# Issuing the Gram products of two heads alternately into two PSUM banks

## The chip, the cores and the metric

The kernel runs on one core of a Trainium2 chip. The metric is device time in microseconds (us) from start to end of one execution. The engines named below are PE (TensorE, the matrix engine; PEld is its loading of weights), DVE (VectorE), ACT (ScalarE), POOL (GpSimd) and SP (SyncE, which here issues all DMA transfers). PE writes only to PSUM, of which the kernel uses eight banks of 128 partitions by 512 floats; DVE and ACT carry results from there to SBUF.

## The reference

Three stages follow one another. The first is a delta-rule attention over 4 batches of 8 heads, 768 positions, head size 48; the other two are gated networks over the 3072 tokens.

```python
k_n = k / (np.linalg.norm(k, axis=-1, keepdims=True) + 1e-06)
for t in range(S):
    y[:, :, t] = einsum('bhd,bhde->bhe', q[:, :, t], state)
    v_old = einsum('bhde,bhd->bhe', state, kt)
    state = state + bt[:, :, :, None] * einsum('bhd,bhe->bhde', kt, vt - v_old)
...
x = attn_out as (3072, 384)
xn = x / sqrt(mean(x * x) + 1e-06) * rms_g
g = xn @ w_gate;  val = xn @ w_val                 # 384 -> 1536
x = (g * sigmoid(g) * val) @ w_out                 # 1536 -> 384
h = x @ w_in                                       # 384 -> 2048
out = (h * tanh(log1p(exp(h)))) @ w_out2           # 2048 -> 384
```

## The kernel before

The tokens are cut into 24 units of 128. Phase 1 (up to about 1075 us) does attention and the first network unit by unit; phase 2 does the second network in six tiles of 512 tokens. Within a unit the recurrence over 128 positions is solved in closed form: for each head a 128 by 128 matrix of products between keys (the Gram matrix) is formed, and the inverse of one plus its strictly upper part is built in seven levels.

Phase 1 is a software pipeline written as slots. In the slot of unit c the network of unit c, the state chain of unit c+1 and the inversion of unit c+2 are interleaved: `slot` gives every step a place between 0 and 1 by its number in its stream, sorts all steps by place, and each engine then issues its part of the steps in that order. An engine does its instructions strictly in its written order and waits on semaphores where a step needs another engine's result. The slots of units 2 to 19 are a loop of 9 turns with two slots each, in which the inversions of units 4 to 21 lie; the others are written out, with the inversions of units 0 to 3 and of 22 and 23. The two slots ahead of unit 0, in which units 0 and 1 are inverted, also split the weights of the first network (lines 717 and 946), and PE has a filler product (line 1112) after each inversion step there.

The inversion's steps are listed at line 108: KT and BT (transposes of the keys and of the weighted keys, line 1059), GA0 to GA3 (Gram products, line 1070), then P, T and Z of the levels, each in halves a and b of four heads. Step number i writes PSUM bank i mod 2, so GA0 and GA2 write bank 0, and GA1 and GA3 write bank 1. The eight heads lie in four pairs; of a pair, one head's 48 rows are on partitions 0 to 63 and the other's on 64 to 127. GA0 takes the lower heads of pairs 0 and 1, GA1 their upper heads, GA2 and GA3 the same of pairs 2 and 3. Each step is two matmuls of 64 rows by 256 columns, one per pair, and a float32 matmul stands in the trace as two records, so a step is 4 records and a unit has 16.

What follows each step: DVE masks the bank's 512 columns into `NA` (line 872, one instruction a step, in the order GA0 to GA3). Between the instruction of GA0 and that of GA1, DVE has the Z of the state chain (line 895). A step may write its bank only when the step two before it has left that bank. POOL waits for the `NA` of GA1 and then masks level 1 of half a into `Noff` (line 602); it waits for the `NA` of GA3 and then does level 1 of half b, level 2 of a, level 2 of b, and so on. PE's step P at level 2 (line 1096) needs those of level 2. The products of the first network (line 1191: three of 512 columns for each block of 128 rows) stand between the steps and are called a piece here.

Of the kernel before, what the change touches and what calls it, by code (L numbers as in the profile page):

```python
# [30 lines left out]
P = 128  # L31
# [75 lines left out]
def inversion_steps():  # L107
    steps = ["KT", "BT", "GA0", "GA1", "GA2", "GA3", "P1a", "P1b"]
    for level in range(2, LEVELS + 1):
        kinds = "PTZ" if level < LEVELS else "PZ"  # L110
        steps += [f"{kind}{level}{half}" for kind in kinds for half in "ab"]
    return steps


INV = inversion_steps()
# [45 lines left out]
def build(nc, k_tok, v_tok, beta_tok, q_col, w_gate, w_val, w_out, rms_g, w2_in, w2_out, consts, consts16, out_col, x2_col):  # L161
# [10 lines left out]
    DP = 64  # L172
    KT = DM // P
# [9 lines left out]
    with ExitStack() as ctx:  # L183
        def sb(stack, name, shape, dt):
            return stack.enter_context(nc.sbuf_tensor(name, shape, dt))

        def sem(name):
            return ctx.enter_context(nc.semaphore(name))
# [14 lines left out]
        knT = sb(a, "knT", [P, PAIRS, P], F32)  # L203
        bqT = sb(a, "bqT", [P, 2, PAIRS, 2, P], F32)
# [58 lines left out]
        mm = sb(b, "mm", [P, 2, TILE], F32)  # L263
# [6 lines left out]
        X = bank[0:2]  # L270
# [18 lines left out]
        s_imm = sem("s_imm")  # L289
# [54 lines left out]
        def iev(u, step): return u.count(len(INV_DVE), INV_DVE.index(step) + 1)  # L344
        def iea(u, step): return u.count(len(INV_ACT), INV_ACT.index(step) + 1)
        def pm(u, level, half): return u.count(2 * LEVELS, 2 * (level - 1) + half + 1)
# [8 lines left out]
        def columns(x, level, odd):  # L355


            w = 2 ** (level - 1)
            if len(x.shape) == 2:
                return x.rearrange("p (g j w) -> p g j w", j=2, w=w)[:, :, odd, :]  # L360
            return x.rearrange("p h (g j w) -> p h g j w", j=2, w=w)[:, :, :, odd, :]
# [5 lines left out]
        def wait_inv_out(eng, u, *steps):  # L367

            by_act = [INV_ACT.index(s) for s in steps if s in BY_ACT]
            by_dve = [INV_DVE.index(s) for s in steps if s not in BY_ACT]  # L370
            if by_act:
                eng.wait_ge(s_iea, iea(u, INV_ACT[max(by_act)]))
            if by_dve:
                eng.wait_ge(s_iev, iev(u, INV_DVE[max(by_dve)]))

        def loaded(eng, sems, u, per):

            n = u.c // 2 + 1
            eng.wait_ge(sems[u.par], n * per if u.turn is None else u.turn * per + n * per)
# [661 lines left out]
        def _(pe):  # L1041
# [6 lines left out]
            def inv(step, u):  # L1048
                i = INV.index(step)
                dst = X[i % 2]  # L1050

                out = [INV[i - 2]] if i >= 2 else []
                if i < 2 and u.back(1).exists():
                    wait_inv_out(pe, u.back(1), INV[i - 2])
                if step in ("KT", "BT"):
                    pe.wait_ge(s_prep, u.count(PREP_N, PREP_N))
                    src = kn[:, u.par, :, :] if step == "KT" else nbk[:, :, :]
                    for pair in range(PAIRS):
                        mm = nc.tensor.transpose(dst[:, pair * P:(pair + 1) * P],  # L1059
                                                 src[:, 2 * pair:2 * pair + 2, :].rearrange("p h d -> p (h d)"), ident[:, :])  # L1060
                elif step[:2] == "GA":

                    i, j = int(step[2]), int(step[2]) % 2
                    wait_inv_out(pe, u, "KT", "BT", *out)
                    if i == 0:
                        loaded(pe, s_q, u, 32)
                    rows = slice(j * DP, (j + 1) * DP)
                    for m in range(2):
                        pair = i // 2 * 2 + m
                        mm = nc.tensor.matmul(dst[:, 2 * P * m:2 * P * (m + 1)], knT[rows, pair, :],  # L1070
                                              bqT[rows, u.par, pair, :, :].rearrange("p w t -> p (w t)"), start=True, stop=True)
                else:
                    level, half = int(step[1]), "ab".index(step[-1])
                    ab = step[-1]
                    if step[0] == "P":
                        pe.wait_ge(s_pm, pm(u, level, half))
                        if level > 1:
                            out.append(f"{'P' if level == 2 else 'T'}{level - 1}{ab}")
                    elif step[0] == "T":
                        out.append(f"P{level}{ab}")  # L1080
                        if level == 2:
                            pe.wait_ge(s_tt1, u.count(HALVES, half + 1))
                        else:
                            out.append(f"Z{level - 1}{ab}")
                    elif level == LEVELS:
                        out += [f"P{level}{ab}", f"Z{level - 1}{ab}"]
                    wait_inv_out(pe, u, *out)
                    if u.turn is None and u.c == 0 and level > 1:
                        pe.wait_ge(s_eye, level - 1)
                    for h in range(half * HH, (half + 1) * HH):  # L1090
                        i = h % HH
                        half_to = dst[:, i * P // 2:(i + 1) * P // 2]
                        if step[0] == "P" and level == 1:
                            mm = nc.tensor.matmul(dst[:, i * P:(i + 1) * P], Noff[:, 1, h, :], ident16, start=True, stop=True)
                        elif step[0] == "P":
                            mm = nc.tensor.matmul(half_to, Noff[:, level % 2, h, :], columns(Tm[:, h, :], level, 0),  # L1096
                                                  start=True, stop=True)
                        elif step[0] == "T":
                            mm = nc.tensor.matmul(half_to, Tt[:, h, :], columns(Pm[:, level - 2, h, :], level, 0),  # L1099
                                                  start=True, stop=True)  # L1100
                        elif level < LEVELS:
                            mm = nc.tensor.matmul(half_to, Pm[:, level - 2, h, :], columns(Tt[:, h, :], level, 1),  # L1102
                                                  start=True, stop=True)
                        else:
                            mm = nc.tensor.matmul(dst[:, i * P:(i + 1) * P], Pm[:, level - 2, h, :], Tt[:, h, :],
                                                  start=True, stop=True)
                mm.then_inc(s_imm, 1)
                if u.turn is None and u.c < 2:


                    for _ in range(KEEP_WARM):
                        nc.tensor.matmul(psO[:, :], ident16, const16[:, 0:4, :].rearrange("p n c -> p (n c)"), start=True, stop=True)
# [105 lines left out]
            def weights(step, _):  # L1218
# [4 lines left out]
            pe.wait_ge(s_ready, 1)  # L1223
            pe.wait_ge(s_const, 48)
            phase1_slots(pe, {"prep": prep, "inv": inv, "chain": chain, "norm": norm, "xT": xT, "mlp": mlp, "x2": x2_out,
                              "weights": weights, "weights2": weights2}, 0.0, lambda: None)

# [84 lines left out]
```

## Time and profile before

| what | value |
|---|---|
| time, median of 3 runs (lowest, highest) | 1554.6 us (1554.14, 1565.43) |
| span of the profiled execution | 1552.8 us |
| PE busy, weight load busy | 93%, 72% |
| DVE, POOL, ACT busy | 74%, 47%, 45% |
| chain that ended last: PE, DVE, issue, POOL | 70%, 20%, 6%, 3% |
| mean granted clock of PE | 0.991 of full speed |

The profiled execution's own time is not given apart from its span; the span runs from the first to the last instruction, and the three timed runs lie 1.3 to 12.6 us above it. Times in the rows are us from the start of the span; a matmul's duration includes its way through the array, so matmuls that follow each other overlap in the rows, and it is the distance of their starts that counts.

### The profile page before, as it was taken

To read this page: it belongs to the slowest core of one execution; us is meant where nothing else is said; L and a number is where in the kernel's file an instruction comes from. 1 tells how busy PE (TensorE), PEld (TensorE's weight loads), DVE (VectorE), ACT (ScalarE), POOL (GpSimd) and SP (SyncE) were. 2 spreads that over 40 slices of the span, in tenths; PEclk is the share of its full clock that TensorE was granted. 3 is DMA by queue.
4 is the path that set the end of the run, shared out by engine and by line. 5 is a ranking of instruction groups with operands and counts; after the bars stand their busy time and mean duration, and the time that the engine had idled before them with its cause. 6 is when DMAs were issued, how large, how long until landed. Compare 5 with 4: busy or idle time off the path is not lost.

```text
span 1552.8 us, 30524 instructions
## 1 busy us (share of the span) xinstructions
PE 1448.1 (93%) x10164; PEld 1114.7 (72%) x10164; DVE 1143.2 (74%) x2194; ACT 704.9 (45%) x1481; POOL 735.7 (47%) x580
## 2 busy tenths in 40 slices
PE   5889999999999999999999999998789999999997
PEld 3557777777777777777777777787567666666765
DVE  6776666666666666666666666545999999999997
ACT  2343333333333333333333333335766666666665
POOL 4444334444444444334444444400666666666664
PEclk9899999999999999999999999999899999999999
DMA  3310000000000000000000000004000000000000
GB/s 102 111 48 22 21 7 22 20 20 20 20 20 20 15 20 20 20 5 20 20 20 20 20 20 11 7 25 174 21 21 21 21 21 21 21 21 21 1 21 21
DMA packets 40239, 42.98 MB, mean 28 GB/s; under 512 B 6000, under 2 KB 34288, under 8 KB 39792
## 3 DMA queue, kind: packets, MB, share of 16 engines
q1 hardware_dynamic: 40176, 42.15, 8.8%
q8 instruction: 38, 0.62, 0.2%
q14 instruction: 25, 0.20, 0.0%
HBM read 32.70 MB, written 9.44 MB: 27 GB/s over the span
## 4 chain that ended last, share of the span: by engine, by line
PE 70%; DVE 20%; issue 6%; POOL 3%; ACT 1%; DMA 0%; DVEq 0%; POOLq 0%; ACTq 0%
PE bank L1191 21%; PE bank L1213 11%; DVE g_lo L981 6%; PE bank L1070 5%; PE bank L1252 4%; DVE th L988 4%; DVE ww L999 4%; PE bank L1237 3%; DVE eh L1006 3%; PE bank L1130 3%; PE bank L1143 3%; POOL Noff L602 3%; PE bank L1096 2%; PE bank L1099 2%; PE bank L1203 2%
## 5 line engine op out<-in xcount | busy, mean ns | idle before, releaser
L602 POOL TENSOR_TENSOR Noff<-NA,const 128x512 f16<-128x512 f32 x336 | 402.5, 1220 | 364.9 <-PE bank L1096 210.4
L629 POOL TENSOR_TENSOR mm<-mm,rr 128x512 f32<-128x512 f32 x96 | 131.0, 1364 | 232.9 <-ACT rr L761 232.9
L659 ACT CAST Tm<-bank 128x256 f16<-128x256 f32 x240 | 89.4, 373 | 261.9 <-PE bank L1099 260.1
L888 DVE TENSOR_TENSOR Pm<-bank,ident 128x256 f16<-128x256 f32 x288 | 118.2, 417 | 121.3 <-PE bank L1096 120.2
L1252 PE MATMUL bank<-g_hi,w2o_hi 128*128 128x512 f32 x288 | 124.4, 432 | 46.2 <-DVE g_lo L981 45.1
L630 POOL TENSOR_TENSOR th<-ww,rr 128x512 f32<-128x512 f32 x96 | 166.5, 1734 | 0.0
L659 ACT CAST Tt<-bank 128x256 f16<-128x256 f32 x240 | 87.6, 375 | 113.8 <-PE bank L1102 113.3
L872 DVE TENSOR_TENSOR NA<-bank,const 128x512 f32<-128x512 f32 x96 | 64.3, 689 | 96.6 <-PE bank L1070 96.6
L1252 PEld LDWEIGHTS bank<-g_hi,w2o_hi 128*128 128x128 f32 x288 | 54.6, 190 | 94.5 <-DVE g_lo L981 85.7
L1213 PE MATMUL bank<-wo_hi,hT_hi 128*128 128x384 f32 x288 | 119.6, 415 | 0.9 <-DVE hT_lo L938 0.9
L578 POOL TENSOR_TENSOR nbk<-k_raw 128x384 f32<-128x384 f32 x24 | 19.9, 827 | 208.1 <-PE bank L1059 203.3
L981 DVE TENSOR_TENSOR g_lo<-gg,g_hi 128x512 fp32r<-128x512 f32 x96 | 117.0, 1218 | 1.6 <-ACT g_hi L750 1.4
L1252 PE MATMUL bank<-g_hi,w2o_lo 128*128 128x512 f32 x288 | 114.6, 398 | 0.0
L1252 PE MATMUL bank<-g_lo,w2o_hi 128*128 128x512 f32 x288 | 114.2, 397 | 0.0
L1237 PE MATMUL bank<-xt_hi,w2i_hi 128*128 128x512 f32 x288 | 112.8, 392 | 0.1
L1237 PE MATMUL bank<-xt_hi,w2i_lo 128*128 128x512 f32 x288 | 112.6, 391 | 0.0
L1237 PE MATMUL bank<-xt_lo,w2i_hi 128*128 128x512 f32 x288 | 112.2, 390 | 0.0
L750 ACT CAST g_hi<-gg 128x512 fp32r<-128x512 f32 x96 | 59.7, 622 | 102.4 <-DVE gg L992 102.4
L988 DVE SCALAR_TENSOR_TENSOR th<-mm,th 128x512 f32<-128x512 f32 x96 | 106.0, 1105 | 0.0
L1096 PE MATMUL bank<-Tm,Noff 128*128 128x64 f16 x1152 | 80.1, 196 | 25.2 <-POOL Noff L602 24.5
L1191 PE MATMUL bank<-wv_hi,xT_hi 128*128 128x512 f32 x216 | 103.3, 478 | 0.0
L1096 PEld LDWEIGHTS bank<-Tm,Noff 128*128 128x128 f16 x1152 | 52.0, 98 | 71.4 <-issue 24.5
(135 smaller groups left out, 3832.9 us busy)
## 6 DMA issues: line engine op xcount, KB each, us to landing
stage<-w_out SPq DMA_DIRECT2D x7, 768.0 KB, 4.8
k_raw<-k_tok SPq DMA_DIRECT2D x24, 192.0 KB, 2.7
v_raw<-v_tok SPq DMA_DIRECT2D x24, 192.0 KB, 2.5
bqT<-q_col SPq DMA_DIRECT2D x48, 96.0 KB, 2.3
x_col<-x2T SPq DMA_DIRECT2D x24, 192.0 KB, 2.1
xt_lo<-x_col SPq DMA_DIRECT2D x6, 768.0 KB, 4.4
out_col<-ot SPq DMA_DIRECT2D x6, 768.0 KB, 3.5
stage<-w_in SPq DMA_DIRECT2D x3, 1024.0 KB, 5.4
```

What stands on the lines that cost most here:

```text
L602: nc.gpsimd.tensor_tensor(Noff[:, level % 2, hs, :], NA[:, u.par, hs, 0, :], mask, ALU.mult).then_inc(s_pm, 1)
L629: nc.gpsimd.tensor_tensor(mm[:, p, :], mm[:, p, :], rr[:, p, :], ALU.mult).then_inc(s_th, 1)
L630: nc.gpsimd.tensor_tensor(th[:, p, :], ww[:, p, :], rr[:, p, :], ALU.mult).then_inc(s_th, 1)
L659: nc.scalar.copy(dst, src).then_inc(s_iea, 1)
L888: nc.vector.tensor_tensor(dst, half_columns(src, level), eye, ALU.add).then_inc(s_iev, 1)
L981: nc.vector.tensor_tensor(g_lo[:, x.f % 4, :], gg[:, x.f % 2, :], g_hi[:, x.f % 4, :].bitcast(F32), ALU.subtract).then_inc(s_glo, 1)
L988: nc.vector.scalar_tensor_tensor(th[:, p, :], mm[:, p, :], -2.0, th[:, p, :], ALU.add, ALU.mult).then_inc(s_nt, 1)
L1096: mm = nc.tensor.matmul(half_to, Noff[:, level % 2, h, :], columns(Tm[:, h, :], level, 0), start=True, stop=True)
L1191: mm = nc.tensor.matmul(out[:, :], x[:, k, :], w[:, k, cols], start=(k == 0 and n == 0), stop=(k == KT - 1 and n == 2))
L1213: mm = nc.tensor.matmul(psO[:, 0:DM], x[:, c % 2, f, :], w[:, FT * c + f, :], start=(c == 0 and f == 0 and n == 0), stop=(c == CH - 1 and ...
L1237: mm = nc.tensor.matmul(HB[x.f % 4][:, :], w[:, k, cols], xx[:, p, k, :], start=(k == 0 and n == 0), stop=(k == KT - 1 and n == 2))
L1252: mm = nc.tensor.matmul(O2[i][:, :], w[:, x.f, cols], g[:, x.f % 4, :], start=(x.f == 0 and n == 0), stop=(x.f == F2 - 1 and n == 2))
```

## The change

GA1 and GA3 issue nothing in their own places any more. GA0 issues its own products and those of GA1, alternately: lower head of pair 0 into bank 0, upper head of pair 0 into bank 1, then the same of pair 1; GA2 does so for pairs 2 and 3. The semaphore of the inversion still counts two steps: the first count is put on the last product of the lower heads, the second on the last of the upper heads. GA2 now waits until both banks have been evicted, where before GA2 waited for bank 0 and GA3 for bank 1. The fillers of line 1112 behind GA1 and GA3 fall away for units 0 and 1, four in all. DVE, ACT, POOL and SP have the same instructions in the same order.

```diff
                 elif step[:2] == "GA":
-
-                    i, j = int(step[2]), int(step[2]) % 2
-                    wait_inv_out(pe, u, "KT", "BT", *out)
-                    if i == 0:
+                    g = int(step[2])
+                    if g % 2:
+                        return
+                    prior = [INV[i - 2], INV[i - 1]]
+                    wait_inv_out(pe, u, "KT", "BT", *prior)
+                    if g == 0:
                         loaded(pe, s_q, u, 32)
-                    rows = slice(j * DP, (j + 1) * DP)
                     for m in range(2):
-                        pair = i // 2 * 2 + m
-                        mm = nc.tensor.matmul(dst[:, 2 * P * m:2 * P * (m + 1)], knT[rows, pair, :],
-                                              bqT[rows, u.par, pair, :, :].rearrange("p w t -> p (w t)"), start=True, stop=True)
+                        pair = g + m
+                        for j in range(2):
+                            rows = slice(j * DP, (j + 1) * DP)
+                            mm = nc.tensor.matmul(X[(i + j) % 2][:, 2 * P * m:2 * P * (m + 1)], knT[rows, pair, :],
+                                                  bqT[rows, u.par, pair, :, :].rearrange("p w t -> p (w t)"), start=True, stop=True)
+                            if m == 1 and j == 0:
+                                mm.then_inc(s_imm, 1)
```

On PE in the loop, from GA0 to GA3, the order before is this (a row is one instruction or several alike; the register rows prepare a wait):

```order
L1070 MATMUL bank<-bqT,knT 128x256 x2
...
L1191 MATMUL bank<-wg_hi,xT_hi 128x512
L1191 MATMUL bank<-wg_lo,xT_hi 128x512
L1191 MATMUL bank<-wg_hi,xT_lo 128x512
L1070 MATMUL bank<-bqT,knT 128x256 x2
L1191 MATMUL bank<-wv_hi,xT_hi 128x512
L1191 MATMUL bank<-wv_lo,xT_hi 128x512
L1191 MATMUL bank<-wv_hi,xT_lo 128x512
L374 REGISTER_ALU
L1070 MATMUL bank<-bqT,knT 128x256 x2
L374 REGISTER_ALU
L1070 MATMUL bank<-bqT,knT 128x256 x2
```

In the changed kernel, where a line's number is 3 to 5 higher, the same place on PE reads:

```order
L1073 MATMUL bank<-bqT,knT 128x256 x4
L1187 REGISTER_ALU
L1196 MATMUL bank<-wg_hi,xT_hi 128x512
L1196 MATMUL bank<-wg_lo,xT_hi 128x512
L1196 MATMUL bank<-wg_hi,xT_lo 128x512
L1196 MATMUL bank<-wv_hi,xT_hi 128x512
L1196 MATMUL bank<-wv_lo,xT_hi 128x512
L1196 MATMUL bank<-wv_hi,xT_lo 128x512
L374 REGISTER_ALU
L1073 MATMUL bank<-bqT,knT 128x256 x4
```

GA1 has moved up over one piece and stands with GA0; the two pieces now follow each other. GA2 and GA3 stood together before as well, each with a wait of its own; now they are one step with one wait.

On DVE in the loop nothing has moved; the order there, in both kernels, is:

```order
L864 COPY bqT<-bank 128x4x128 [waits s_cmm,s_imm]
L872 TENSOR_TENSOR NA<-bank,const 128x2x256 [waits s_pm,s_cmm,s_imm]
L895 TENSOR_TENSOR Z<-bank,beta_v 128x384 [waits s_pbv,s_cmm]
L872 TENSOR_TENSOR NA<-bank,const 128x2x256 [waits s_imm] x3
```

The `NA` of GA1, which PE's GA2 now waits for, stands behind Z.

## Rows read from the trace of the kernel before

**Rows 1.** Page, its first line.
```profile
span 1552.8 us, 30524 instructions
```

**Rows 2.** Chain of waits, 434 to 480 us: start us, us, what.
```profile
435.31 1.06 PE bank L1070 x4
...
444.20 1.34 POOL Noff L602
...
477.49 1.06 PE bank L1070 x4
```

**Rows 3.** Timeline of PE, 435 to 446 us: start, us, what [idle before <-releaser].
```profile
435.25 1.13 PE L1070 MATMUL bank<-bqT,knT 64*128 64x256 f32 x4
436.30 0.50 PE L1191 MATMUL bank<-wg_hi,xT_hi 128*128 128x512 f32 x1
436.64 0.39 PE L1191 MATMUL bank<-wg_lo,xT_hi 128*128 128x512 f32 x1
436.87 0.40 PE L1191 MATMUL bank<-wg_hi,xT_lo 128*128 128x512 f32 x1
437.20 1.13 PE L1070 MATMUL bank<-bqT,knT 64*128 64x256 f32 x4
...
438.83 0.40 PE L1191 MATMUL bank<-wv_hi,xT_lo 128*128 128x512 f32 x1
439.15 1.14 PE L1070 MATMUL bank<-bqT,knT 64*128 64x256 f32 x8
440.23 0.50 PE L1191 MATMUL bank<-wv_hi,xT_hi 128*128 128x512 f32 x1
...
445.65 0.29 PE L1096 MATMUL bank<-Tm,Noff 128*128 128x64 f16 x4 [1.00 <-POOL Noff L602]
```

**Rows 4.** Timeline of PE, 435.1 to 435.3, 436.2 to 436.4, 439.1 to 439.3 us.
```profile
435.25 0.48 PE L1070 MATMUL bank<-bqT,knT 64*128 64x256 f32 x1
...
436.00 0.38 PE L1070 MATMUL bank<-bqT,knT 64*128 64x256 f32 x1
...
439.15 0.49 PE L1070 MATMUL bank<-bqT,knT 64*128 64x256 f32 x2
```

**Rows 5.** Timeline of DVE, 436 to 442 us.
```profile
436.59 0.69 DVE L872 TENSOR_TENSOR NA<-bank,const 128x512 f32<-128x512 f32 x1 [2.02 <-PE bank L1070]
437.20 0.55 DVE L895 TENSOR_TENSOR Z<-bank,beta_v 128x384 f32<-128x384 f32 x1
438.36 0.69 DVE L872 TENSOR_TENSOR NA<-bank,const 128x512 f32<-128x512 f32 x1 [0.62 <-PE bank L1070]
440.32 1.29 DVE L872 TENSOR_TENSOR NA<-bank,const 128x512 f32<-128x512 f32 x2 [1.26 <-PE bank L1070]
```

**Rows 6.** Timeline of POOL, 436 to 447 us.
```profile
441.77 6.31 POOL L602 TENSOR_TENSOR Noff<-NA,const 128x512 f16<-128x512 f32 x5 [1.40 <-DVE NA L872]
```

**Rows 7.** Timeline of all engines, 99.5 to 102.2 us (unit 2).
```profile
99.76 0.55 DVE L895 TENSOR_TENSOR Z<-bank,beta_v 128x384 f32<-128x384 f32 x1
...
101.89 0.50 PE L1070 MATMUL bank<-bqT,knT 64*128 64x256 f32 x2
```

**Rows 8.** Timeline of all engines, 14.2 to 25 us (unit 0).
```profile
14.39 2.04 PE L1070 MATMUL bank<-bqT,knT 64*128 64x256 f32 x4 [0.40 <-issue]
...
16.47 0.69 DVE L872 TENSOR_TENSOR NA<-bank,const 128x512 f32<-128x512 f32 x1 [2.18 <-PE bank L1070]
...
17.08 0.68 DVE L946 TENSOR_TENSOR wg_lo<-stage,wg_hi 128x512 fp32r<-128x512 f32 x1
...
24.10 0.69 DVE L872 TENSOR_TENSOR NA<-bank,const 128x512 f32<-128x512 f32 x1 [1.85 <-PE bank L1070]
```

**Rows 9.** Timeline of DVE, 56.5 to 60.5 us (unit 1).
```profile
57.38 0.68 DVE L872 TENSOR_TENSOR NA<-bank,const 128x512 f32<-128x512 f32 x1
...
59.85 0.69 DVE L872 TENSOR_TENSOR NA<-bank,const 128x512 f32<-128x512 f32 x1 [0.69 <-PE bank L1070]
```

**Rows 10.** Busy time by stretch: us, PE, PEld, DVE, ACT, POOL, granted clock, DMA.
```profile
532.30:535.80 3.50, 3.50 (x24) 2.82 (x24) 1.64 (x3) 1.23 (x3) 2.34 (x3) 0.51 0.00 0
```

## The prediction

> **What bounds the kernel now.** I read the page first: the profiled execution spans 1552.8 us [rows 1], and PE is busy nearly throughout. Since only the inversion in phase 1 changes, the chain of waits comes next, for one slot in the middle of the loop. It goes from one unit's GA0 at 435.31 to the next unit's at 477.49, so a slot takes 42.18 us, and it runs on PE but for one place, a mask of POOL at 444.20 [rows 2]. The timeline of PE shows that place from the other side: PE stands idle 1.00 us ahead of the second half of step P2 at 445.65, and POOL's `Noff` ends it [rows 3]. What POOL does then begins at 441.77, when DVE's `NA` of GA3 is there, and goes on without a pause [rows 6]. So a slot has two stretches: from the start of GA2 to P2 it is set by GA2 and GA3, their two evictions, and three masks of POOL, while PE has about a microsecond to spare; everything else is PE's own work without gaps. **What the change is worth in a slot is how much earlier GA2 and GA3 are done.** Whatever moves their start moves POOL's masks, P2 and all that PE does behind P2.
>
> Now the Gram products themselves. GA0 alone takes from 435.25 to the start of the piece at 436.30, that is 1.05 us for 4 records. GA2 and GA3, adjacent on PE, take from 439.15 to 440.23, 1.08 us for 8 [rows 3]. Within 0.15 us of the first start there is one record in GA0, whose last starts at 436.00, 0.75 behind the first; but there are two in GA2 with GA3 [rows 4]: the two halves of the array already work side by side there, although all of GA2 is issued ahead of all of GA3. So the second pair has nothing to gain from alternating; the first pair, separated today by a piece, has one whole step to gain.
>
> **PE's side, part by part.** GA0 with GA1 should take the 1.08 us that GA2 with GA3 take, so the first piece behind them starts at 436.30 as now, within 0.03. GA1's step goes, and with it one change from full-height to half-height products and one back. In a piece the products start 0.34 and 0.23 apart [rows 3]; without GA1 the next piece joins on, and its three products start about 0.24 apart. The last product of the two pieces then starts at 436.87 + 3 x 0.24 = 437.59, and with the 0.32 us from such a start to GA2's (438.83 to 439.15) PE reaches GA2 at 437.91, against 439.15 now: 1.24 us earlier.
>
> **The added wait.** GA2 must now see GA1's bank evicted, not only GA0's. DVE's order there is `NA` of GA0 at 436.59, Z at 437.20, `NA` of GA1 at 438.36, the last after an idle 0.62 us that GA1's products end [rows 5]. With GA1 done beside GA0, that idle time goes. Two `NA` in a row take 1.29 us where one takes 0.69, so an instruction starts 0.09 ahead of its forerunner's end; the `NA` of GA1 starts at 437.20 + 0.55 - 0.09 = 437.66 and ends at 438.35. From its end to GA2's start I take 0.10: now the `NA` ends at 439.05 and GA2 starts at 439.15 [rows 3, 5], and from the end of POOL's mask (445.54) to P2 it is 0.11 [rows 2, 3]; the bounds are 0.05 and 0.15. So GA2 starts at 438.45, 0.70 us earlier than now, and PE stands idle 0.54 us ahead of it. Behind this wait on PE are GA2, a piece and the chain's products, and their readers on DVE, ACT and POOL, all moved up together; Z stays where it is, and its readers on PE, which come only behind the piece that starts at 440.23 today [rows 3], still find it there at 437.75.
>
> Here the limit is the eviction, not the array. The Trainium skill's page "TensorEngine Tiling (Array Packing)", section "PSUM Bottleneck", says that packing speeds up TensorE and not the evacuation of PSUM, so that the copies can become the bottleneck. By PE's side alone the unit would gain 1.24 us, by the evictions of the rows 0.70; the page speaks for the smaller, but what decides it are DVE's rows.
>
> **How often.** In the loop (units 4 to 21, 18 of them) it is 0.70. Units 2, 3, 22 and 23 are written out, and DVE's evictions begin sooner there: in unit 2 Z starts at 99.76, so the `NA` of GA1 would end at 99.76 + 0.46 + 0.69 = 100.91 and GA2 start at 101.01, where it starts at 101.89 now [rows 7]: 0.88 each. Unit 0 has the filler and a slow start: GA0 at 14.39, its `NA` at 16.47, a piece of the weight split at 17.08, and the `NA` of GA3 only at 24.10 [rows 8]. With the change the `NA` of GA1 follows the split at 17.68 and ends at 18.37, GA2 starts at 18.47, its eviction 2.08 later (as 16.47 - 14.39) at 20.55, that of GA3 0.60 later at 21.15: 2.95 earlier. That stretch is DVE's and POOL's serial work, so I count 2.9, with 0 and 3 as ends, since the weight splits could hold it back. In unit 1 the `NA` of GA1 at 57.38 already has DVE busy right up to it [rows 9]: GA2 could start at 58.16, the eviction of GA3 at 59.92, where it is at 59.85 now. I count -0.1. The four fillers lie within these two figures. SP's transfers have no step in the stretch that moves past them.
>
> **The sum.** 18 x 0.70 = 12.6, 4 x 0.88 = 3.5, with 2.9 and -0.1: 18.9 us. The span becomes 1552.8 - 18.9 = 1533.9. The median of the runs shown is 1554.6, 1.8 above the span, and is moved by as much: **1535.7 us**. With 0.05 more or less of latency in 22 units (1.1 us) and unit 0 between 0 and 3, this case alone runs from 1534 to 1540.
>
> Overlap need not be perfect for it. If, in alternating order, a record runs beside its neighbour only, the upper half ends one record (0.22 us) later; the evictions are behind Z anyway, the second `NA` 0.60 behind the first, and PE has 1.0 us to spare ahead of P2. Nothing in the sum changes.
>
> **The rivals.**
> - *PE sets the start of GA2 after all* (the `NA` of GA1 is done sooner than I think): 22 x 1.24 + 2.8 = 30.1, so 1524.5 us. Against it: DVE's order puts Z ahead.
> - *Issued alternately, the halves do not work side by side.* It is the change not doing what it says. With 8 records 0.22 apart, GA0 with GA1 end 0.8 later, PE reaches GA2 0.4 to 0.5 ahead of today, and the last eviction of the second pair, which starts 0.41 us behind the last record (as 438.36 behind 437.20 + 0.75), ends about 0.3 earlier than today: 22 x 0.3 = 6.6, so 1548 us. For it: no row shows alternation. Against it: two records start together in [rows 4] with three records of the lower half still ahead of the upper half's first.
> - *Slower: every change of half empties the array.* Going from full to half height costs 0.32 us from start to start. If each of the 8 records paid that, the first starts 7 x 0.32 = 2.24 ahead of the last; a group takes 2.24 + 0.30 and not 1.05, PE reaches GA2 at 439.40, 0.25 late, and the eviction of GA3 ends 2.24 + 0.41 + 0.69 = 3.34 behind GA2's start, against 2.46 now (439.15 to 441.61, from 440.32 + 1.29). That is 1.13 us a unit, 22 times, 24.9 us: 1579.5. It turns from gain to loss at about 0.24 us a record. Against it: lower and upper half start together today. The Trainium skill's page "TensorEngine Tiling (Array Packing)", section "Key Properties", says that a change of the tiling mode drains the array and a change of the tile alone does not; the trace agrees, with 0.32 us for the one and two starts within 0.15 us for the other.
> - *The time is given back.* PE gets a second idle stretch of half a microsecond a slot. The granted clock fell to its lower level, 1.2 GHz (0.51 over 3.50 us), once in the loop, at 532.30 [rows 10], a little behind the idle 1.00 us that each slot has; with PE's work there at half speed it cost 1.7 us. Ten falls more would take 17 of the 19 us: about 1552. Nothing in the other 21 units points to that. A step that hangs on something which does not move up with GA2 would end the same way.
>
> **How the numbers follow.** The chances: 0.76 for the forecast, 0.04 for PE setting the start, 0.08 for no overlap, 0.05 for the slower case, 0.07 for the time given back. The range of 1527 to 1548 takes in the forecast with a clock fall or two either way and half of the no-overlap case; what it leaves out is 0.04 + 0.04 + 0.05 + 0.07 = 0.20. A measurement of this kernel can tell about 1% from no change, 15.5 us, so the line is at 1539.1, only 3.4 us above the forecast; I give the forecast 0.85 to fall below it. Faster by over 1%: 0.76 x 0.85 + 0.04 = 0.69. Slower by over 1%: 0.05. Within 1%: 0.26.
>
> **What would show it.** In the timeline of PE: 8 Gram records in about 1.08 us, twice a unit; two pieces joined between them; a new idle stretch of about 0.5 us ahead of the second pair that DVE's `NA` ends. On DVE: no idle time between Z and the `NA` of GA1. Slots of 41.48 us from GA0 to GA0 in the loop. The idle 1.00 us ahead of P2 stays as it is. It is wrong if the second pair does not start about 0.70 us earlier in its slot, if the 8 records take much over 1.3 us, or if the slots shrink by less than the start of GA2 moves.

## The result, and the profile after

The changed kernel takes 1537.45 us (median of 4 runs, 1535.3 to 1541.03), the kernel before 1556.45 us in runs beside it; the ratio is 0.9866, with a 95% interval of 0.9828 to 0.9905. The forecast was 1535.7 us. The profiled execution took 1539.5 us. From the page of its profile: the span, PE's busy time, and two of the costliest groups (line, engine, out<-in and count; busy us, mean ns of one; idle time ahead of them and what ended most of it).

```profile
span 1537.7 us, 30468 instructions
...
PE 1420.0 (92%) x10160; PEld 1103.3 (72%) x10160; DVE 1144.3 (74%) x2194; ACT 705.0 (46%) x1481; POOL 735.3 (48%) x580
...
L872 DVE TENSOR_TENSOR NA<-bank,const 128x512 f32<-128x512 f32 x96 | 63.8, 686 | 77.3 <-PE bank L1073 77.3
...
L1101 PE MATMUL bank<-Tm,Noff 128*128 128x64 f16 x1152 | 80.1, 196 | 24.6 <-POOL Noff L602 23.7
```

The span is 15.1 us shorter than before [rows 1]. The last row says that PE still waits for POOL's masks at P2, some 24 us in all.

The chain of waits over one slot of the loop shows what sets the time now (start us, us, what):

```profile
346.73 1.11 PE bank L1073 x8
...
348.39 0.23 issue
348.62 0.55 DVE Z L895
349.17 0.61 DVE NA L872
349.82 1.13 PE bank L1073 x8
...
354.86 1.34 POOL Noff L602
...
388.15 1.11 PE bank L1073 x8
```

The slot, from GA0 to GA0, is 41.42 us, where it was 42.18 [rows 2]. Before, the chain stayed on PE from GA0 to GA2. Now it leaves PE in between, goes through Z and the `NA` of GA1 on DVE, and comes back at the second pair: the added wait is the limit. POOL's mask ahead of P2 is in it as before.

The timeline of PE for the same slot (start, us, what, [idle before <-releaser]):

```profile
346.66 1.14 PE L1073 MATMUL bank<-bqT,knT 64*128 64x256 f32 x8
347.73 0.50 PE L1196 MATMUL bank<-wg_hi,xT_hi 128*128 128x512 f32 x1
...
349.00 0.40 PE L1196 MATMUL bank<-wv_hi,xT_lo 128*128 128x512 f32 x1
349.82 1.13 PE L1073 MATMUL bank<-bqT,knT 64*128 64x256 f32 x8 [0.42 <-DVE NA L872]
350.88 0.50 PE L1196 MATMUL bank<-wv_hi,xT_hi 128*128 128x512 f32 x1
...
356.32 0.29 PE L1101 MATMUL bank<-Tm,Noff 128*128 128x64 f16 x4 [1.00 <-POOL Noff L602]
```

The first pair's 8 records take 1.07 us (346.66 to 347.73), as long as GA0 alone took for its 4 (1.05, [rows 3]). The second pair starts 3.16 us behind GA0 (3.15 in the other slots; before, 439.15 - 435.25 = 3.90), behind a new idle time of 0.42 us that DVE's `NA` ends. The idle 1.00 us at P2 is still there.

DVE in the same stretch:

```profile
348.01 0.69 DVE L872 TENSOR_TENSOR NA<-bank,const 128x512 f32<-128x512 f32 x1 [2.01 <-PE bank L1073]
348.62 0.55 DVE L895 TENSOR_TENSOR Z<-bank,beta_v 128x384 f32<-128x384 f32 x1
349.08 0.68 DVE L872 TENSOR_TENSOR NA<-bank,const 128x512 f32<-128x512 f32 x1
350.98 1.29 DVE L872 TENSOR_TENSOR NA<-bank,const 128x512 f32<-128x512 f32 x2 [1.22 <-PE bank L1073]
```

The `NA` of GA1 follows Z without a pause; the idle 0.62 us of [rows 5] is gone. It ends at 349.76, and GA2 starts 0.06 us later.

In three of the loop's slots, and in the one in which unit 2 is inverted, there is something else. Busy time by stretch (us; PE, PEld, DVE, ACT, POOL; granted clock; DMA) shows one such place and an ordinary one:

```profile
274.10:277.60 3.50, 3.50 (x22) 2.85 (x21) 1.64 (x3) 1.17 (x3) 2.44 (x3) 0.51 0.00 0
280.00:283.50 3.50, 3.50 (x36) 2.86 (x35) 3.07 (x8) 1.12 (x3) 1.34 (x2) 1.00 0.00 0
```

The granted clock falls to its lower level, 1.2 GHz, for 3.4 us at 106.9, 274.1, 731.5 and 898.8 us, each time 2.2 to 2.4 us behind the restart that ends the idle 1.00 us at P2. A slot with a fall takes 43.0 us, 1.6 more. Before, there was one in this part [rows 10], and its slot was 1.6 longer too (43.77 against 42.17).

### The profile page after: what moved, and what is told of

It is laid out like the page before. It is cut to its first block, busy times and chain, and to the rows that moved or that the text cites. A ratio compares the mean times of both kernels' runs of the same rounds, so it can differ in the third digit from the quotient of the medians.

```text
span 1537.7 us, 30468 instructions
## 1 busy us (share of the span) xinstructions
PE 1420.0 (92%) x10160; PEld 1103.3 (72%) x10160; DVE 1144.3 (74%) x2194; ACT 705.0 (46%) x1481; POOL 735.3 (48%) x580
## 4 chain that ended last, share of the span: by engine, by line
PE 67%; DVE 22%; issue 7%; POOL 3%; ACT 1%; DVEq 0%; DMA 0%; POOLq 0%; ACTq 0%
PE bank L1196 18%; PE bank L1218 11%; DVE g_lo L981 6%; PE bank L1257 4%; DVE th L988 4%; DVE ww L999 4%; PE bank L1073 4%; PE bank L1242 3%; PE bank L1135 3%; DVE eh L1006 3%; PE bank L1148 3%; POOL Noff L602 3%; PE bank L1101 2%; PE bank L1104 2%; PE bank L1208 2%
## 5 line engine op out<-in xcount | busy, mean ns | idle before, releaser
L1196 PE MATMUL bank<-wg_hi,xT_hi 128*128 128x512 f32 x216 | 103.8, 480 | 0.0
```

The source lines that it names most:

```text
L1196: mm = nc.tensor.matmul(out[:, :], x[:, k, :], w[:, k, cols], start=(k == 0 and n == 0), stop=(k == KT - 1 and n == 2))
```

## The experiments

**Theory A:** a unit gains because lower and upper half now stand next to each other on PE; their order among themselves is worth nothing. How much it gains is set by the `NA` of GA1 behind Z. Some of it is lost again to falls of the clock behind the idle microsecond at P2. **Rivals:** the alternation is what overlaps the halves; PE sets the start of the second pair; the falls come from somewhere else. e1 to e4 ran on one chip, where the kernel before had a median of 1556.26 us, e5 to e8 on another, where it had 1558.74; each ratio is to the runs on the same chip. "GA2" is the start of the second pair (where its halves are separate steps, of the lower one) behind GA0 in the loop, "slot" the usual distance from GA0 to GA0 there, and "falls" counts the falls of the clock in units 2 to 23 of the one profiled execution.

| kernel | median us | ratio to before (95%) | GA2, us | slot, us | falls |
|---|---|---|---|---|---|
| before | 1556.45 | | 3.90 | 42.17 | 1 |
| changed | 1537.45 | 0.9866 (0.9828, 0.9905) | 3.15 | 41.42 | 4 |
| e1 grouped | 1538.89 | 0.9881 (0.9817, 0.9946) | 3.15 | 41.42 | 2 |
| e2 second pair only | 1558.17 | 1.0019 (0.9983, 1.0056) | 3.91 | 42.17 | 2 |
| e3 first pair only | 1546.36 | 0.9926 (0.9892, 0.9961) | 2.66 | 41.56 | 5 |
| e4 Z later | 1525.80 | 0.9793 (0.9723, 0.9864) | 2.69 | 40.95 | 1 |
| e5 filler | 1532.88 | 0.9838 (0.9783, 0.9893) | 3.15 | 41.42 | 0 |
| e6 first pair only, Z later | 1523.76 | 0.9777 (0.9721, 0.9833) | 2.66 | 40.93 | 1 |
| e7 first pair only, early Tt | 1521.95 | 0.9778 (0.9720, 0.9837) | 2.66 | 40.92 | 0 |
| e8 Z later, filler | 1521.68 | 0.9760 (0.9706, 0.9813) | 2.69 | 40.95 | 0 |

### e1: grouped instead of alternate

The same two joint steps, but both lower heads first and then both upper heads.

```diff
-                    for m in range(2):
-                        pair = g + m
-                        for j in range(2):
+                    for j in range(2):
+                        for m in range(2):
+                            pair = g + m
```

> The two steps of a pair of banks stay together, but are issued one after the other (both lower heads, then both upper heads) instead of alternately. Theory A (what counts is that the halves stand next to each other on PE, not the alternation): the 8 records take 1.06 to 1.08 us as in the changed kernel, GA2 starts 3.15 us behind GA0 in the loop, slots of 41.4 us, about 1537 us. Theory B (alternation makes the overlap): a half starts only beside its neighbour in the order, the 8 records take about 1.7 us, and the time lies near 1545 to 1548 us.

It took 1538.89 us (1537.62 to 1542.13), with the usual slots of the changed kernel. The timeline of PE, cut to the first 0.1 us or so of each pair:

```profile
387.45 0.49 PE L1073 MATMUL bank<-bqT,knT 64*128 64x256 f32 x2
...
390.60 0.49 PE L1073 MATMUL bank<-bqT,knT 64*128 64x256 f32 x2 [0.41 <-DVE NA L872]
```

Two records start together although three of the lower half stand between them in the order. All 8 start 0, 0.01, 0.32, 0.33, 0.54, 0.55, 0.75 and 0.77 us behind the first; alternated, the last three are at 0.54, 0.75 and 0.76. Alternating does nothing; standing together does it.

### e2: only the second pair alternated

GA0 and GA1 as before, GA2 and GA3 joined, alternated, with one wait.

```diff
-                    if g % 2:
+                    if g == 3:
                         return
...
+                    if g == 2:
...
+                    else:
+                        i, j = int(step[2]), int(step[2]) % 2
+                        wait_inv_out(pe, u, "KT", "BT", *out)
```

> Only GA2 and GA3 are issued alternately with one wait; GA0 and GA1 stay as in the kernel before. Theory A: GA2 and GA3 overlapped before, so the 8 records still take 1.08 us, the second pair starts 3.9 us behind GA0, slots stay at 42.17 us and the time at that of the kernel before, 1554 to 1558 us. Theory B: the alternation is the gain, and it is faster by 5 us or more.

1558.17 us (1555.17 to 1570.18), ratio 1.0019. On PE:

```profile
393.16 1.13 PE L1084 MATMUL bank<-bqT,knT 64*128 64x256 f32 x4
...
395.11 1.13 PE L1084 MATMUL bank<-bqT,knT 64*128 64x256 f32 x4
...
397.07 1.14 PE L1072 MATMUL bank<-bqT,knT 64*128 64x256 f32 x8
398.13 0.50 PE L1205 MATMUL bank<-wv_hi,xT_hi 128*128 128x512 f32 x1
```

and on DVE:

```profile
396.28 0.69 DVE L872 TENSOR_TENSOR NA<-bank,const 128x512 f32<-128x512 f32 x1 [0.62 <-PE bank L1084]
```

The pair takes 1.06 us (397.07 to 398.13) where it took 1.08 before [rows 3], at the same place, 3.91 behind GA0. This half of the change is worth nothing. The joint wait costs nothing either, but only just: the `NA` of GA1 ends at 396.97, 0.10 ahead of the pair.

### e3: only the first pair joined

GA0 with GA1 as in the change; GA2 and GA3 as before, each with its own wait. So GA2 need not wait for the `NA` of GA1.

```diff
-                    if g % 2:
+                    if g == 1:
                         return
...
+                    else:
+                        i, j = int(step[2]), int(step[2]) % 2
+                        wait_inv_out(pe, u, "KT", "BT", *out)
```

> Only GA0 and GA1 are joined and alternated; GA2 and GA3 are separate steps again, each with the wait for its own bank. Theory A, carried on (the eviction of GA3 sets the slot, and it stands behind that of GA2 on DVE): GA2 starts at PE's arrival, about 2.66 us behind GA0 instead of 3.15, GA3 when GA1's bank is free at 3.15, its eviction 0.5 to 0.6 us earlier than in the changed kernel, slots of about 40.9 us, time 1525 us. Rival (the start of the last Gram step alone counts): same as the changed kernel, 1537 us, slots 41.4 us.

This missed. GA2 starts at 2.66 and the `NA` of GA3 at 4.43 behind GA0, each 0.49 ahead of the changed kernel, as expected. But a slot takes 41.56 us, 0.14 longer than the changed kernel's, and the time is 1546.36 us (1541.31 to 1553.11). The timelines of DVE, POOL and PE ahead of P2, in a slot whose GA0 starts at 390.11:

```profile
396.73 1.21 DVE L880 TENSOR_TENSOR Tt<-Noff,const 128x512 f16<-128x512 f16 x1 [1.05 <-PE bank L1109]
397.86 0.68 DVE L882 TENSOR_TENSOR Tm<-bank,ident 128x512 f16<-128x512 f32 x1
398.46 0.78 DVE L880 TENSOR_TENSOR Tt<-Noff,const 128x512 f16<-128x512 f16 x1
399.16 0.68 DVE L882 TENSOR_TENSOR Tm<-bank,ident 128x512 f16<-128x512 f32 x1
...
395.38 2.28 POOL L602 TENSOR_TENSOR Noff<-NA,const 128x512 f16<-128x512 f32 x2 [0.86 <-DVE NA L872]
...
399.90 0.29 PE L1111 MATMUL bank<-Tm,Noff 128*128 128x64 f16 x4 [1.01 <-DVE Tm L882]
```

And the same place in the changed kernel, where GA0 starts at 388.08:

```profile
394.71 0.58 DVE L880 TENSOR_TENSOR Tt<-Noff,const 128x512 f16<-128x512 f16 x1 [0.56 <-PE bank L1099]
395.21 0.67 DVE L882 TENSOR_TENSOR Tm<-bank,ident 128x512 f16<-128x512 f32 x1
...
393.84 1.16 POOL L602 TENSOR_TENSOR Noff<-NA,const 128x512 f16<-128x512 f32 x1 [1.35 <-DVE NA L872]
```

On DVE, `Tt` (line 880) adds the identity to a masked `Noff`, and `Tm` (line 882) adds it to the result of PE's step P of level 1; P2 reads `Tm`. `Tt` starts at the same place in both slots, 6.62 and 6.63 behind GA0, since DVE issues it behind the wait for that step P, which does not move. POOL's masks have moved up by half a microsecond. So in the changed kernel `Tt` meets the end of a mask (393.84 + 1.16 = 395.00) and is done at 395.29; in e3 it comes after that mask, meets the next one near its start, and is done at 397.94, 0.28 behind that mask's end (395.38 + 2.28 = 397.66). It lasts 1.21 instead of 0.58, everything behind it on DVE comes 0.6 later, and P2's second half now waits for DVE's `Tm` instead of for POOL. What the earlier GA2 gave is lost there. e6 and e7 test this reading.

The rows show that `Tt` doesn't end before the mask that it meets. The Trainium skill's page "SBUF — State Buffer", section "SBUF: two separate sides", says that a GpSimd instruction that reads SBUF and a VectorE instruction with two SBUF inputs share a pair of ports under an exclusive lock, held by the one that starts first for its whole instruction. The trace agrees: `Tt` and the masks read SBUF tensors, and in the four places shown, these two and those of e6 and e7 below, `Tt` ends 0.28 or 0.29 us behind a mask's end, whether it then lasted 0.55 or 1.22. So do all other `Tt` of the ten profiles, 48 in each, but one: that one (e7, at 956.81 us) starts while no mask runs and takes 0.42 us. So `Tt` waits in the changed kernel too, only for a mask that is nearly done.

The slots alone do not make the 8.9 us between the medians of e3 and of the changed kernel. In the profiles unit 23's GA0 comes 8.9 us later in e3 (979.67 against 970.78). Of that, 2.9 stand already at unit 2, and 3.0 are 21 slots of 0.14 more. The rest is falls of the clock, five (at 317.5, 443.8, 570.1, 696.4 and 863.6 us, the last one twice as long) against four.

### e4: Z behind the eviction of GA1

The changed kernel, with DVE's Z issued behind the `NA` of GA1 instead of ahead of it.

```diff
+                    if i == 1 and late:
+                        state_z(late.pop())
...
                 if step == "KS":
-                    dve.wait_ge(s_cmm, cmm(u, "KS"))
...
+                    if u.turn is not None or u.c + 1 < UNITS:
+                        late.append(u)
+                    else:
+                        state_z(u)
```

> The changed kernel with Z on DVE moved behind the eviction of GA1. Theory A (GA2 waits for GA1's eviction, which stands behind Z): the eviction of GA1 starts about 1.95 us behind GA0 instead of 2.42, GA2 starts at 2.66 to 2.75 instead of 3.15, slots shrink from 41.4 to about 40.95 us, time about 1527 us. Rival C (PE's own work sets the slot and the wait costs nothing): slots stay at 41.4 us and the time at 1537 us; a third case, that Z's readers now wait, would lengthen the slots beyond 41.4 us.

1525.80 us (1520.11 to 1529.25), every slot of the loop 40.94 to 40.96 us. The timeline of DVE and that of PE in the slot from 380.23:

```profile
381.57 1.29 DVE L872 TENSOR_TENSOR NA<-bank,const 128x512 f32<-128x512 f32 x2 [2.10 <-PE bank L1084]
382.78 0.55 DVE L897 TENSOR_TENSOR Z<-bank,beta_v 128x384 f32<-128x384 f32 x1
...
382.92 1.13 PE L1084 MATMUL bank<-bqT,knT 64*128 64x256 f32 x8
```

Both `NA` are done at 382.86, and GA2 starts 2.69 behind GA0 with no idle time named: 1.21 us earlier than before, and only 0.03 behind the 2.66 of the kernels in which it need not wait for GA1. The masks and `Tt` move together here (`Tt` lasts 0.58), so the 0.46 us go into the slot. Nothing that reads Z is late. The limit in the changed kernel is Z's place on DVE.

### e5: PE kept busy ahead of P2's second half

The changed kernel, with four products of 512 columns, read by nobody, ahead of the wait of P2's second half, from unit 2 on.

```diff
                     if step[0] == "P":
+                        if step == "P2b" and (u.turn is not None or u.c >= 2):
+                            for _ in range(4):
+                                nc.tensor.matmul(psY[:, :], ident16, const16[:, 0:4, :].rearrange("p n c -> p (n c)"), start=True, stop=True)
```

> The changed kernel with four products of 512 columns, whose result nobody reads, on PE ahead of the second half of step P2, where PE waits 1.00 us for POOL in every slot of units 2 to 23. Theory (the fall of the granted clock about 12 us behind GA0, which made 4 slots of the changed kernel 43.0 instead of 41.4 us, comes from that idle microsecond): no slot in the loop is longer than 41.5 us, the fillers (0.86 us) lie within the wait, and the time is 3 to 6 us below that of the changed kernel, 1531 to 1534 us. Rival (the falls have another cause, as the idle 0.42 us ahead of GA2): as many long slots as before and 1537 us.

1532.88 us (1530.75 to 1535.13). The timeline of PE around P2:

```profile
350.92 0.29 PE L1104 MATMUL bank<-Tm,Noff 128*128 128x64 f16 x4
351.04 1.03 PE L1083 MATMUL bank<-const 128*128 128x512 f16 x4
352.21 0.29 PE L1104 MATMUL bank<-Tm,Noff 128*128 128x64 f16 x4
```

P2's second half stays 1.29 us behind its first (355.03 to 356.32 in the changed kernel): the products fit into the idle time. All slots of the loop take 41.42 or 41.43 us, and the granted clock stays at the upper level from 88 to 1067 us, though the idle 0.42 us ahead of GA2 is still there.

One profile without falls would not show where they come from, since e4 has none in its loop either, with the idle microsecond in place. All ten together say more. In the seven kernels in which PE waits 1.00 us at P2, 16 of 154 slots of units 2 to 23 have a fall, each 1.9 to 2.4 us behind the end of that wait; in the three in which the wait is 0.14 (e5, e8) or about 0.70 us (e7), none of 66. Five of the seven, the kernel before among them, have no idle time ahead of GA2, so that rival is out. So the falls hang on the idle microsecond at P2; why it is followed by a fall in some slots only stays open.

### e6 and e7: e3 without the collision

e6 is e3 with Z behind the `NA` of GA1 as in e4. e7 is e3 with DVE's `Tt` issued ahead of the wait for PE's step P:

```diff
+                if step[:2] == "P1":
...
+                    dve.wait_ge(s_pm, pm(u, 1, half))
+                    nc.vector.tensor_tensor(Tt[:, hs, :], Noff[:, 1, hs, :],
+                                            ident16.unsqueeze(1).to_broadcast([P, HH, P]), ALU.add).then_inc(s_tt1, 1)
+                dve.wait_ge(s_imm, imm(u, step))
```

> GA0 and GA1 joined, GA2 and GA3 as separate steps with separate waits, and Z on DVE behind the eviction of GA1. Theory (the version with separate steps alone lost its half microsecond because DVE's Tt, waiting for PE's P1, met POOL's next mask; with Z behind, P1 moves up as well and the meeting is gone): slots of 40.95 us as with Z moved and one joint step, about 1526 us. Rival (separate steps or separate waits cost something of their own): slots of 41.4 us or more, 1537 us or more.

> The version with only the first pair joined (slots of 41.56 us), with DVE's Tt of level 1 issued before DVE waits for PE's P1 instead of behind it; Z stays where it was. Theory (there Tt started at 6.63 us behind GA0, 0.24 us into a mask of POOL, and stayed until that mask had ended, 1.21 us instead of 0.58, which made the Tm that P2 needs 0.6 us late): Tt a ends by 6.8 us and Tm a starts at about 6.65 instead of 7.75, P2 is released by POOL again, slots of 40.9 to 41.1 us, time 1533 to 1537 us. Rival (PE's own work or the early second pair sets that slot): slots stay at 41.5 us and the time at 1546 us.

e6 took 1523.76 us (1520.65 to 1526.35) with slots of 40.93 us in the loop. DVE and POOL in its timeline, slot from 381.74:

```profile
387.91 0.55 DVE L882 TENSOR_TENSOR Tt<-Noff,const 128x512 f16<-128x512 f16 x1 [0.59 <-PE bank L1120]
...
387.01 1.16 POOL L602 TENSOR_TENSOR Noff<-NA,const 128x512 f16<-128x512 f32 x1 [1.32 <-DVE NA L872]
```

Here PE's step P of level 1 comes earlier too, `Tt` starts at 6.17 behind GA0 and meets the first mask, which ends at 388.17; it is done at 388.46.

e7 took 1521.95 us (1520.28 to 1529.04) with slots of 40.92 us (one of 41.15, without a fall), 11 us below the lower end of what I had expected. Its DVE, POOL and PE, slot from 379.15:

```profile
384.64 1.22 DVE L864 TENSOR_TENSOR Tt<-Noff,const 128x512 f16<-128x512 f16 x1
385.78 0.68 DVE L886 TENSOR_TENSOR Tm<-bank,ident 128x512 f16<-128x512 f32 x1
...
384.42 1.16 POOL L602 TENSOR_TENSOR Noff<-NA,const 128x512 f16<-128x512 f32 x1 [0.86 <-DVE NA L878]
...
388.31 0.29 PE L1115 MATMUL bank<-Tm,Noff 128*128 128x64 f16 x4 [0.70 <-POOL Noff L602]
```

`Tt` waits out most of a mask here as well, 1.22 us, but an earlier one (until 385.58), and while it does, DVE has nothing else to do: `Tm` starts at 385.78, 6.63 behind GA0, where in e3 it is 7.75. P2 waits for POOL again, 0.70 us. The collision was what e3 lost, and separate steps for the second pair cost nothing.

### e8: both improvements

e4 with the products of e5.

> The changed kernel with Z on DVE behind the eviction of GA1 and the four unread products ahead of the second half of P2. If both gains are what they seem, slots of 40.95 us with no long one, 1520 to 1526 us, with a narrower spread than with Z moved alone (1520.1 to 1529.3). Rival (the fillers delay P2 or POOL now that the slot is shorter): slots over 41 us and a time at or above 1526 us.

1521.68 us (1520.94 to 1525.83), slots of 40.95 to 40.97 us, none with a fall. Its ratio, 0.9760, is the lowest of all, but e4, e6, e7 and e8 cannot be told apart by their intervals, so the runs do not show that the products add anything to e4. All four are faster than the kernel before. Their slowest runs (1529.25 us at most) lie below the fastest of the changed kernel (1535.3) as well, and their slots are shorter, though the interval of e4's ratio overlaps that of the changed kernel.

## Why the prediction came out right

**The bound.** It said that a slot shrinks by what GA2 and GA3 move up. GA2 moved 0.75 us (3.90 to 3.15), the slot 0.75 (42.17 to 41.42). That holds in e4 too (0.46 and 0.47 against the changed kernel). It does not hold always: in e3 GA2 moved 0.49 further and the slot grew, because `Tt` did not move with it. "A step that hangs on something which does not move up with GA2" stood among the rivals without a name; the name is `Tt`.

**The overlap.** 8 records in 1.08 us were forecast, 1.07 measured. The rivals without overlap (1548) and with an emptied array at each change of half (1579.5) are out; e2 shows that the second pair has none of the gain, e1 that the order within a pair has none, and e3, in which only the first pair is joined, that GA2 moves up by that alone.

**The added wait.** GA2 was put at 0.70 us earlier by Z and two evictions; it is 0.75. The `NA` of GA1 ends 3.10 us behind GA0, as summed; GA2 follows it by 0.06 us instead of 0.10, which is the difference. One of the two sources of the 0.10 was no wait: GA2 of the kernel before waited for the `NA` of GA0 only, long done, and the `NA` of GA1 happened to end 0.10 ahead of it. The new idle time is 0.42 us and not 0.54, because the row counts it from the end of the last product (349.40), 0.08 behind the place from which I counted, and because GA2 is 0.04 earlier. In units 2, 3, 22 and 23 the gain is 0.84 (3.90 to 3.06), not 0.88. Z's readers on PE read it through ACT, which the prediction left out (ACT casts it to `Zr` by 349.71, PE reads that at 351.68); it cost nothing. The rival that PE sets the start, 1524.5 us, is what e4 all but makes true: there GA2 moves by 1.21 us, and the time is 1525.80. The Trainium skill's page "TensorEngine Tiling (Array Packing)", section "PSUM Bottleneck", had spoken for the evictions as the limit; the runs agree, with 0.75 us behind Z and 1.21 without it.

**Units 0 and 1.** Forecast 2.9 and -0.1; unit 2's GA0 comes 2.86 earlier (95.13 instead of 97.99). This agreement is partly luck. In e1, whose Gram products in unit 0 run at the pace of before (0.43 apart), the eviction of GA3 starts 6.80 behind GA0 against 9.71 [rows 8], 2.9 earlier as summed, yet unit 2 begins only 0.32 us earlier. In the profiles of the changed kernel and of the eight experiments unit 2's GA0 lies between 92.4 and 98.1 us; the granted clock fell there for stretches of different length (3.4 to 17.1 us). The size of this term is not settled.

**The sum and what was given back.** 18 x 0.75 + 4 x 0.84 + 2.86 = 19.7 us. Of that, three more falls of the clock than before took 3 x 1.6 = 4.8, which leaves 14.9; the spans differ by 15.1. A fall was priced at 1.7 us and costs 1.6. The rival of the time given back was right in that falls come. But it put them down to the new idle stretch ahead of GA2, and they follow the idle microsecond that was there before; and they took 4.8 us, not 17. That the change brings more of them is not shown: e1, with the same slots, has two, and so has e2, with the slots of the kernel before.

That the medians differ by 19.0 us, where 18.9 was forecast, is therefore luck in part: the runs of the changed kernel spread over 5.7 us, those of the kernel before over 11.3. The four runs of the changed kernel have spans of 1537.7, 1539.2, 1533.6 and 1533.5 us at mean granted clocks of 0.982, 0.981, 0.985 and 0.986; the forecast was 1533.9. The mean does not say whether the loop or the first two units lost the time.

## What to carry to other kernels

Work on the two halves of the partitions overlaps as soon as it stands together in the engine's order; look for pairs that are split by other work, not for an order within the pair. When two steps are joined, their waits are joined too: put the evictions that they wait for ahead of everything else on the evicting engine (here 0.46 us a unit, almost two thirds of the change's own gain again). And when a step is moved up, list what runs beside it on the engines that do not move, for a stall that only changes its place (e3: 0.6 us more in one `Tt`) can cost as much as the one that was removed.

## What the hardware showed that was not expected

A DVE addition of f16 in SBUF that takes 0.42 us in the one place where it begins with no POOL mask running takes 1.21 or 1.22 us when it begins just behind the start of one, and ends 0.28 us behind that mask; it makes a large difference (0.58 or 1.21 us) whether it comes 0.3 us before a mask's end or 0.2 us after the next one's start.

PE's clock fell to 1.2 GHz, for 1.6 us of lost time or twice that each, about 2 us behind an idle microsecond, in 16 of 154 slots and not in the others. With four products that nobody reads put into the idle time there was no fall in 44 slots; e5's median is 4.6 us below the changed kernel's, but the intervals of their ratios overlap.

A record of the upper half of the array starts 0.01 us behind the first of the lower half, with three records of the lower half still ahead of it in the order (e1). So products on different halves do not start strictly in their written order, as the section on the kernel before has it of every engine; the rows of the kernel before already had this [rows 4].
